# Chunked attention and two dense layers on one core: values and the next scores share a slot, and the second layer's output stays feature-major

**Profile.** The page is one execution under the profiler, slowest core; times in us unless marked ns, Lnnn a source line. Parts: engine busy times, 40 slices in busy tenths (PEclk is TensorE's granted clock), DMA queues, the critical chain, the costliest instruction groups (busy, mean ns, idle before and its releaser), DMA issues.

```text
span 866.9 us, 14785 instructions
## 1 busy us (share of the span) xinstructions
PE 860.0 (99%) x5595; PEld 808.0 (93%) x5595; DVE 590.8 (68%) x1201; ACT 364.6 (42%) x729; POOL 0.7 (0%) x6
## 2 busy tenths in 40 slices
PE   8999999999999999999999999999999999999998
PEld 7999999999999999999999999999999999999996
DVE  6766654554554554454667988888778888788886
ACT  4543322322232232233455556446445446445444
POOL 0000000000000000000000000000000000000000
PEclk9999999999999999999999999999999999999999
DMA  6533111011101111000331000000000000000000
GB/s 217 185 140 117 61 38 37 14 37 37 38 24 36 36 36 33 15 0 25 122 128 44 25 0 38 1 1 37 1 1 36 0 0 24 12 0 0 36 0 36
DMA packets 12712, 36.21 MB, mean 42 GB/s; under 512 B 1664, under 2 KB 1664, under 8 KB 12672
## 3 DMA queue, kind: packets, MB, share of 16 engines
q1 hardware_dynamic: 12672, 35.66, 11.7%
HBM read 30.93 MB, written 4.72 MB: 41 GB/s over the span
## 4 chain that ended last, share of the span: by engine, by line
PE 96%; DVE 2%; DMA 0%; issue 0%; ACT 0%; DVEq 0%; ACTq 0%
PE bank L341 16%; PE bank L343 15%; PE bank L342 15%; PE bank L359 8%; PE bank L361 8%; PE bank L360 8%; PE bank L385 8%; PE bank L386 7%; PE bank L384 7%; PE bank L294 2%; PE bank L318 1%; PE bank L303 1%; PE bank L416 1%; DMA area<-w_in_dram 0%; DVE up_lo L657 0%
## 5 line engine op out<-in xcount | busy, mean ns | idle before, releaser
L341 PE MATMUL bank<-x_hi,up_hi 128*128 128x384 f32 x768 | 262.3, 342 | 1.0 <-DVE x_lo L672 1.0
L343 PE MATMUL bank<-x_hi,up_lo 128*128 128x384 f32 x768 | 257.9, 336 | 0.0
L342 PE MATMUL bank<-x_lo,up_hi 128*128 128x384 f32 x768 | 257.5, 335 | 0.0
L722 DVE TENSOR_TENSOR area<-area 128x384 f32<-128x384 f32 x96 | 53.5, 558 | 154.5 <-ACT area L522 154.3
L522 ACT ACTIVATE area<-bank 128x384 f32<-128x384 f32 x96 | 47.1, 491 | 253.9 <-PE bank L343 253.8
L341 PEld LDWEIGHTS bank<-x_hi,up_hi 128*128 128x128 f32 x768 | 144.2, 188 | 7.5 <-issue 1.3
L342 PEld LDWEIGHTS bank<-x_lo,up_hi 128*128 128x128 f32 x768 | 144.2, 188 | 4.0
L343 PEld LDWEIGHTS bank<-x_hi,up_lo 128*128 128x128 f32 x768 | 144.1, 188 | 0.0
L359 PE MATMUL bank<-g_hi,down_hi 128*128 128x384 f32 x384 | 128.4, 334 | 0.4 <-DVE g_lo L732 0.4
L361 PE MATMUL bank<-g_hi,down_lo 128*128 128x384 f32 x384 | 128.4, 334 | 0.0
L360 PE MATMUL bank<-g_lo,down_hi 128*128 128x384 f32 x384 | 128.3, 334 | 0.0
(11 more groups left out here) (62 smaller groups left out, 941.3 us busy)
## 6 DMA issues: line engine op xcount, KB each, us to landing
area<-qk_dram SPq DMA_DIRECT2D x16, 512.0 KB, 3.3
area<-w_in_dram SPq DMA_DIRECT2D x16, 512.0 KB, 3.3
area<-w_out_dram SPq DMA_DIRECT2D x16, 512.0 KB, 3.2
out_dram<-area SPq DMA_DIRECT2D x18, 256.0 KB, 2.1
area<-v_dram SPq DMA_DIRECT2D x16, 256.0 KB, 2.6
acts<-qk_dram SPq DMA_DIRECT2D x2, 512.0 KB, 5.1
acts<-v_dram SPq DMA_DIRECT2D x2, 256.0 KB, 6.2
s_col<-gate_scale_dram SPq DMA_DIRECT2D x1, 0.5 KB, 7.1
```

What stands on the lines that cost most here:

```text
L341: nc.tensor.matmul(pre, w_hi, x_hi[:, d, :], start=d == 0, stop=False)
L342: nc.tensor.matmul(pre, w_hi, x_lo[:, d, :], start=False, stop=False)
L343: last = nc.tensor.matmul(pre, w_lo, x_hi[:, d, :], start=False, stop=d == KD - 1)
L722: nc.vector.tensor_tensor(h, h, h, ALU.mult).then_inc(square_done, 1)
```

**Timings so far.**

- median of the timed runs: 869.16 us
- span of the profiled execution, first to last instruction: 866.9 us
- the median less this span: 2.24 us
- TensorE busy: 860.0 us
- VectorE busy: 590.8 us
- ScalarE busy: 364.6 us
- granted TensorE clock, mean over the span: 1.000 of the full 2.4 GHz

**Reference program.**

```python
scores = scale * np.matmul(q_c, k_c.transpose(0, 1, 2, 4, 3))     # 64 x 64 in each chunk
scores = scores - np.max(scores, axis=-1, keepdims=True)
attn = np.exp(scores)
attn = attn / (np.sum(attn, axis=-1, keepdims=True) + 1e-09)
out = np.matmul(attn, v_c)
x = out, by token: 2304 x 512

h = x @ w_in;  r = np.maximum(h, 0.0)            # 512 -> 2048
x = (s * (r * r) + b) @ w_out                    # 2048 -> 512

h = x @ w_in2                                    # 512 -> 2048
sp = np.where(h > 20.0, h, np.log1p(np.exp(np.minimum(h, 20.0))))
y = (h * np.tanh(sp)) @ w_out2                   # 2048 -> 512
```

**Modification.**

- Attention's values of unit k and the scores of unit k+1 are issued in one slot, between up and down of a step, at steps 4, 9 and 13 of tiles 0 to 4. The transposes stay behind down, two steps after the scores. Fourteen slots hold both; the first scores (unit 3, step 0) and the last values (unit 17, step 77) stand alone.
- Scores use all four quadrants. For this the values go to columns 0 to 255 and the scores and transposes to columns 256 to 511 of two banks.
- The transposed probabilities are written over the probabilities, so `probs_t` is gone.
- Layer 2's down is the same code as layer 1's (12 matmuls of 384 columns, weights stationary), the output is feature-major, ScalarE copies 4 blocks of 384 elements for each tile into `acts`, and these are stored from there, 192 KB each. The host transposes the output back.
- The last two steps are whole again, not in blocks.
- The last three weight pieces all use raw buffer 1, each loaded when the one before it has been split.
- There are no hardware loops: all tiles are written out on each engine.
- The early values are split by one instruction for each engine and unit instead of two.

```diff
+VALUES_STEP = dict(zip(range(EARLY, NATT), [16 * t + f for t in range(NT - 1) for f in (4, 9, 13)]))
+SCORES_STEP = {k: VALUES_STEP.get(k - 1, 0) for k in VALUES_STEP}
+TRANSPOSE_STEP = {k: SCORES_STEP[k] + 2 for k in VALUES_STEP}
-SCORES_AT = {5 * j: j for j in range(PER)}
-SOFTMAX_AT = {5 * j + 1: j for j in range(PER)}
-TRANSPOSE_AT = {5 * j + 2: j for j in range(PER)}
-VALUES_AT = {5 * j + 3: j for j in range(PER)}
...
+RAW_SLOT = [i % 2 if i < FIRST_BESIDE_MISH else 1 for i in range(len(PIECE_ORDER))]
...
             def att_scores(k, which=0):
+                if k < EARLY:
+                    pe.wait_ge(qk_loaded[which], 16)
+                else:
+                    pe.wait_ge(qk_loaded[0], 16 * (k - EARLY + 2))
+                    pe.wait_ge(probs_t_done, k if k > EARLY else 1)
-                for i in range(BLOCKS):
-                    for a in range(2):
+                for i in range(KD):
+                    for a, c in ((0, 0), (1, 1), (0, 1), (1, 0)):
                         rows = slice(a * CHUNK, (a + 1) * CHUNK)
-                        last = nc.tensor.matmul(s[rows, i, :], b["qk"][rows, i, :], b["qk"][rows, BLOCKS + i, :],
-                                                start=True, stop=True)
+                        cols = slice(c * CHUNK, (c + 1) * CHUNK)
+                        last = nc.tensor.matmul(s[cols, a, i, :], b["qk"][rows, 2 * i + c, :],
+                                                b["qk"][rows, BLOCKS + 2 * i + c, :], start=True, stop=True)
                 last.then_inc(scores_ready, 1)
...
-                for j in range(PER):
-                    if end is not None:
-                        pe.wait_ge(end_lo, PER * end + j + 1)
-                    if f == 0 and not first:
-                        pe.wait_ge(out_staged, PER * (T - NT - 1) + j + 1)
-                    tok = slice(j * P, (j + 1) * P)
-                    y = sums[j][:, :]
-                    nc.tensor.matmul(y, g_hi[:, f % 2, tok], w_hi, start=f == 0, stop=False)
-                    nc.tensor.matmul(y, g_hi[:, f % 2, tok], w_lo, start=False, stop=False)
-                    last = nc.tensor.matmul(y, g_lo[:, f % 2, tok], w_hi, start=False, stop=f == KF - 1)
...
-            with pe.Fori(2, NT - 1) as T:
-                tile_layer1(T)
...
+            for T in range(2 * NT):
+                lag = LAG1 if T < NT else LAG2
                 for f in range(KF):
+                    step = KF * T + f
+                    up(T, f)
+                    if step in VALUES_AT:
+                        att_values(VALUES_AT[step])
+                    if step in SCORES_AT:
+                        att_scores(SCORES_AT[step])
+                    if T == NT and f < LAG2:
+                        if f < LAG1:
+                            down(T - 1, KF + f - LAG1)
+                    elif step >= lag:
+                        down((step - lag) // KF, (step - lag) % KF)
+                    if step in TRANSPOSE_AT:
+                        att_transpose(TRANSPOSE_AT[step])
             for f in range(KF - LAG2, KF):
-                down2(2 * NT - 1, f, end=f - (KF - 2) if f >= KF - 2 else None)
+                down(2 * NT - 1, f)
...
             def x_hi_early(k):
                 act.wait_ge(att_ready, k + 1)
-                for c in range(2):
-                    tok = slice(k * ATT + c * CHUNK, k * ATT + (c + 1) * CHUNK)
-                    o = att_banks[k][c][:, 0:KD * CHUNK].rearrange("p (i n) -> p i n", i=KD)
-                    nc.scalar.activation(x_hi[:, :, tok], o, ACT.Copy).then_inc(early_hi, 1)
+                dst = x_hi[:, :, k * UNIT:(k + 1) * UNIT].rearrange("p (b h) t -> p b h t", h=2)
+                nc.scalar.activation(dst, values_of(k), ACT.Copy).then_inc(early_hi, 1)
...
+            def att_store(k):
                 dve.wait_ge(att_ready, k + 1)
+                if k + 1 < NATT:
+                    dve.wait_ge(scores_ready, k + 2)
+                dst = acts[:, :, k * UNIT:(k + 1) * UNIT].rearrange("p (b h) t -> p b h t", h=2)
+                nc.vector.tensor_copy(dst, values_of(0)).then_inc(att_done, 1)
...
+            end = 2 * KF * NT - 1
+            residual_step(end)
+            mish_lo(end - 1)
+            newton_step(end)
+            tanh_step(end)
+            mish_step(end)
+            mish_lo(end)
```

More of the change, by code:

```diff
@@ L329, in up @@
                     pe.wait_ge(relu_done, n - 1)
+                if layer == 1 and first and f in (2, 3):
+                    pe.wait_ge(att_done, NATT)
                 if layer == 1 and not (first and f < 4):
@@ L632, in _ @@
             w_hi(2)
-            tile_layer1(0, first=True, pieces=0)
-            with act.Fori(1, NT - 1) as T:
-                tile_layer1(T)
-            tile_layer1(NT - 1, attention=False, pieces=NT - 1, last=True)
-            gate_hi(KF * NT - 1, 1)
-            exp_step(NT, 0, first=True)
-            tile_layer2(NT, first=True)
-            tile_layer2(NT + 1, second=True)
-            with act.Fori(NT + 2, 2 * NT - 1) as T:
-                tile_layer2(T)
-            tile_layer2(2 * NT - 1, last=True)
@@ L649, in _ @@
+            mish_hi(2 * KF * NT - 1)
+            for d in range(KD):
+                y_out(2 * NT - 1, d)
         @block.vector
@@ L855, in _ @@
             dve.wait_ge(cols_loaded, 32)
-            tile_layer1(0, first=True, pieces=0)
-            with dve.Fori(1, NT - 1) as T:
-                tile_layer1(T)
-            tile_layer1(NT - 1, attention=False, pieces=NT - 1, last=True)
-            gate_lo(KF * NT - 1, 1)
-            tile_layer2(NT, first=True)
-            with dve.Fori(NT + 1, 2 * NT - 1) as T:
-                tile_layer2(T)
-            tile_layer2(2 * NT - 1, last=True)
-            gate = gate_steps(KF * 2 * NT - 1, 3, end=1)
@@ L866, in _ @@
-            next(gate)
-            end_lo_blocks(0)
-            next(gate)
-            next(gate)
-            next(gate)
-            end_lo_blocks(1)
+            for T in range(NT):
+                for f in range(KF):
+                    step = KF * T + f
+                    if f < KF - 1:
+                        square(step)
+                    if step > 0:
+                        gate_lo(step - 1)
+                    if f == KF - 1:
+                        split_x(T + 1)
+                        square(step)
+                    gate(step)
+                    if f == LAG1 - 1 and T > 0:
+                        y_out(T - 1)
+                    if step in VALUES_AT:
+                        att_store(VALUES_AT[step])
+                    if step in SCORES_AT:
+                        centre(SCORES_AT[step])
+                    if step in SOFTMAX_AT:
+                        normalise(SOFTMAX_AT[step])
+                    if (T, f) in SPLIT_AT:
+                        w_lo(SPLIT_AT[T, f])
```

706 lines of the change are left out of this document (302 added, 404 removed).

**After the run.** Run time went down by 1.6%.

The changed kernel takes 855.28 us (median of 4 runs, 854.75 to 855.75). The kernel before took 869.35 us beside it (4 runs). The ratio is 0.984, with a 95% interval of 0.983 to 0.986: 14.1 us, or 1.6%, faster. The forecast was 855.3 us. The profiled execution has a span of 853.6 us; its own time was 855.42, 1.8 us more, and the median lies 1.7 above the span. The forecast had the span at 853.1 and 2.24 us on top. So the total agrees better than its parts do, and the parts are what follows.

A forecast was written before the change was run, and what follows sets the result against it. TensorE, busy for 860.0 of 866.9 us, was taken as the bound. 866.9 - 11.6 - 2.5 - 0.7 + 1.0 = 853.1 us of span, plus 2.24 gives 855.3 us; range 853 to 860.

The forecast's parts named there:

- Merged slots, 11.6 us: Layer 1's slots: values and scores together cost 1.28 us, so 0.83 us is gained at each of 14 merges.
- quadrants don't help: Scores in merged slots gain nothing from four quadrants; 6.2 us less gain, time about 862 us; chance 0.04.
- new-wait rival: Merged slots: VectorE makes `g_lo` late, or the second set pays the fixed part; 3 to 7 us; chance 0.08.
- VectorE beside the slot, 0: Merged steps: VectorE's store, row maximum and weight split fit, cost 0; without cover up to 0.5 us a slot.
- Layer 2, 2.5 us: Layer 2's down in 384 columns: steps fall from 4.186 to 4.160 us, 2.36 over 91 steps, about 0.1 around.
- The bound 0: Layer 2's steps: if the 26 ns come from the load on other engines, they stay and nothing is gained.
- the number of matmuls counts: Layer 2's down: 12 matmuls instead of 9 cost 4.0 us more, the 2.5 not gained; 861.8 us; chance 0.01.
- Loops, 0: Tiles written out on each engine: neither loop edges nor fetching about 46 packets instead of 27 costs or gains anything.
- The start, 0.7 us: Ahead of first down: shorter scores bring the first result forward about 0.65 us, one instruction fewer some 0.05; between 0 and 1.2.
- The end, +1.0 us: Last two steps without blocks: VectorE's longer chain ends the span at 867.9 against 866.9; loss between 0.6 and 1.6.
- From span to time, 2.24 us: Whole kernel: the median of timed runs lies 2.24 us above the profiled span, added to the forecast span of 853.1.

The follow-up runs named there:

- the order experiment: Changed kernel with the 16 score matmuls reordered, 8 on two diagonal quadrants, then 8 on the other two; span 857.4 us, time 859.2 us (one run).

**Why the prediction was right, and where it was not.**

**Merged slots, 11.6 us.** Right in size and cause. Forecast 1.28 us a slot, measured 1.29; 14 slots gave 14 x (0.83 + 1.28 - 1.29) = 11.5. The step that carried it was the counting of groups: scores had 16, values 8. The group time was taken as 0.055 and is 0.058 in single records. The rival "quadrants don't help" fell by the order experiment and by the scores in a slot of their own, 0.83 us instead of 1.28. The new-wait rival fell by the lack of any wait of TensorE in tiles 0 to 4 behind the first down, and its second half, that the second set pays the fixed part again, by the merged slot's 1.29.

**VectorE beside the slot, 0.** Right: no row of `g_lo` waited for by TensorE between the first down and step 190. Even the scores 2 us later (own slot) brought none.

**Layer 2, 2.5 us.** Right in size: 2.36 over the 91 steps and 0.1 around them. The bound 0, the load of other engines, fell: that load was the same and the 26 ns went. The rival "the number of matmuls counts" fell with it, since 24 matmuls now take 4.160 us where 21 took 4.186. The forecast took the gain from a stretch that lacked the 26 ns, without a cause for them; only part of the cause is known now.

**Loops, 0.** Right within 0.9 us: 46 packets, as counted, and TensorE has no idle time between the first down and step 190.

**The start, 0.7 us.** Wrong: +0.1. Two steps of it failed. The first, that the first result moves up by 0.65 us: the scores did get shorter, and the first row maximum began 0.77 us behind their start instead of 1.20 (7.41 - 6.64, 7.66 - 6.46). But their start was 0.18 later, since 18 idle matmuls take anything from 4.9 to over 6 us. I had read one execution's 5.20 as a fixed part. The rows are the kernel before's and then the changed kernel's:

```profile
6.46 1.15 PE L294 MATMUL bank<-area 64*64 64x64 f32 x32
7.66 0.69 DVE L681 TENSOR_REDUCE row_max<-bank 128x8 f32<-128x512 f32 x1 [6.38 <-PE bank L294]
```

```profile
7.41 0.69 DVE L577 TENSOR_REDUCE row_max<-pre 128x8 f32<-128x512 f32 x1 [6.14 <-PE pre L286]
```

The second, that the load takes 3.97 us: it took 4.28, and 3.4 to 5.0 elsewhere. Two more small things came in: row sums now wait for the normalised probabilities of the unit before, which costs 0.18 where two normalisations are back to back (the distance from L594 to the next L588 is 0.79 instead of 0.61), and the second row maximum starts 0.81 us behind the step before it (L580), because it waits for that one's end. The kernel before has this wait too, but there its longer scores hid it. The second result is thus 0.35 us earlier (8.94 instead of 9.29), not 0.65. What was left of the 0.7 at the split of the first piece was 0.22 us (19.14 to 18.92), and the longer load took it.

**The end, +1.0 us.** Right on the chain, wrong behind it: +0.6. The last down part was forecast to start 10.23 us behind the start of up of step 191 and did at 10.22 (848.42 - 838.20). The term that was mis-sized is the end behind the last matmul: 3.58 forecast, 853.6 - 850.46 = 3.1 measured. I had taken 0.15 off for matmul, copy and the smaller store; ScalarE's last copy ended 0.87 us behind the last matmul's start instead of 1.03, and from there to the end were 2.3 us instead of 2.7. TensorE's waits were 1.02 and 0.42 us, where about 1.2 and 0.6 were forecast.

**From span to time, 2.24 us.** Too much by 0.6: the same count gives 855.28 - 853.6 = 1.7. Each of the changed kernel's four executions took 1.8 us more than its own span. The median of timed runs had been set over the span of an execution that needn't be the median one. The span was forecast 0.5 us too short, the missed 0.8 of the start less the 0.4 of the end. These errors cancel, 0.5 against 0.6 us, and that the total is within 0.1 us is luck.

**To carry to other kernels.**

Where one engine is busy for 99% of the span, count the distance between starts of its own rows around each kind of slot; here differences of 26 ns a step and 0.8 us a slot added up as counted. A merge of small matmuls saved the switch on top of what more quadrants saved, and each could be read from one slot of either kind. What lies ahead of the first steady step should be read from several executions: idle matmuls and first loads differ by a microsecond there, and an order that works once in a profile may be a draw.

**What the runs showed of the hardware.**

- Quadrants of one row half overlap: each 64x64 float32 matmul shows as two records, and groups of four records on four quadrants start 0.058 us apart, as pairs on a diagonal do. With one diagonal ordered behind the other, the second's first matmuls start beside the first's last (13 group starts instead of 16).
- One switch from 128x384 matmuls to 64x64 ones and back costs about 0.21 us and the set's fixed part about 0.16 (between 0.14 and 0.19 by the slots before); both are paid once for values and scores together, 1.29 us instead of two slots of 0.83.
- Streams of 128-row matmuls of these two widths cost by their columns: 0.1733 us for 384 and 0.2311 for 512 (2.080 us for twelve and for nine). But the up part behind a 512-wide down is 26 ns longer in most steps, and behind a 384-wide one it isn't.
- In the first microseconds matmuls of 384 columns are 0.320 us apart, the lower clock of 1.2 GHz, and then 0.173 (2.4 GHz), though the granted clock in the rows of that stretch reads 1.00. The rise came between 4.7 and after 6.9 us in executions that had been busy alike from 1.3 us on.
- A load of 512 KB for the same piece at the same place took from 3.4 to 5.0 us in eight executions.
